# Another split of the mixing product, other orders on all engines, and half of the pooling moved to Pool, in an attention and MLP kernel

**Trace summary.** The page is one execution under the profiler, slowest core; times in us unless marked ns, Lnnn a source line. Parts: engine busy times, 40 slices in busy tenths (PEclk is TensorE's granted clock), DMA queues, the critical chain, the costliest instruction groups (busy, mean ns, idle before and its releaser), DMA issues.

```text
span 726.5 us, 12383 instructions
## 1 busy us (share of the span) xinstructions
PE 717.5 (99%) x5035; PEld 632.7 (87%) x5038; DVE 296.6 (41%) x534; ACT 232.9 (32%) x531; POOL 174.9 (24%) x246
## 2 busy tenths in 40 slices
PE   8899999999999999999999999999999999999998
PEld 4788888988888888888888888888888888888887
DVE  6899984211221122111221122111393756649291
ACT  4677763111201121011210120101282735537270
POOL 7889879960000000000000004343100000000000
PEclk9999999999999999999999999999999999999999
DMA  9866524540000000000000001210001000010101
GB/s 352 282 211 232 214 84 112 137 115 1 1 0 1 1 0 1 1 1 0 1 1 0 1 1 48 68 45 15 0 1 43 10 27 27 1 52 2 53 0 53
DMA packets 17191, 39.87 MB, mean 55 GB/s; under 512 B 2032, under 2 KB 4592, under 8 KB 17136
## 3 DMA queue, kind: packets, MB, share of 16 engines
q1 hardware_dynamic: 17136, 39.09, 16.4%
HBM read 34.35 MB, written 4.72 MB: 54 GB/s over the span
## 4 chain that ended last, share of the span: by engine, by line
PE 98%; DVE 1%; issue 1%; ACT 0%
PE ps L496 28%; PE ps L498 28%; PE ps L497 28%; PE ps L605 3%; PE ps L561 2%; PE ps L512 1%; PE ps L525 1%; PE ps L591 1%; PE ps L665 1%; PE ps L535 1%; PE ps L627 1%; PE ps L572 1%; PE ps L544 1%; PE ps L506 1%; PE ps L577 1%
## 5 line engine op out<-in xcount | busy, mean ns | idle before, releaser
L1034 DVE SCALAR_TENSOR_TENSOR h_lo<-ps,h_hi 128x462 fp32r<-128x462 f32 (+1 forms) x80 | 51.1, 639 | 314.7 <-ACT h_hi L844 314.7
L844 ACT ACTIVATE h_hi<-ps 128x462 fp32r<-128x462 f32 (+1 forms) x80 | 44.5, 557 | 336.8 <-PE ps L498 336.8
L496 PE MATMUL ps<-x_hi,wa_a 128*128 128x462 f32 (+1 forms) x320 | 119.6, 374 | 0.0
L497 PE MATMUL ps<-x_lo,wa_a 128*128 128x462 f32 (+1 forms) x320 | 119.4, 373 | 0.0
L498 PE MATMUL ps<-h_hi,wb 128*128 128x462 f32 (+1 forms) x320 | 119.2, 373 | 0.0
L498 PE MATMUL ps<-x_hi,wa_a 128*128 128x462 f32 (+1 forms) x320 | 119.2, 372 | 0.0
L496 PE MATMUL ps<-h_hi,wb 128*128 128x462 f32 (+1 forms) x320 | 119.1, 372 | 0.0
L497 PE MATMUL ps<-h_lo,wb 128*128 128x462 f32 (+1 forms) x320 | 118.6, 371 | 0.0
L439 POOL CAST wa_a<-stage 128x512 fp32r<-128x512 f32 x16 | 9.8, 614 | 296.1 <-PE ps L498 296.1
L496 PEld LDWEIGHTS ps<-x_hi,wa_a 128*128 128x128 f32 x320 | 60.4, 189 | 7.1
L497 PEld LDWEIGHTS ps<-x_lo,wa_a 128*128 128x128 f32 x320 | 60.5, 189 | 6.8
(11 more groups left out here) (104 smaller groups left out, 1040.1 us busy)
## 6 DMA issues: line engine op xcount, KB each, us to landing
stage<-w_slots SPq DMA_DIRECT2D x48, 256.0 KB, 2.7
qk<-qk_t SPq DMA_DIRECT2D x16, 586.0 KB, 4.7
vg<-v_grp SPq DMA_DIRECT2D x16, 384.0 KB, 5.7
vw<-v_win SPq DMA_DIRECT2D x16, 320.0 KB, 3.0
out_t<-ostage SPq DMA_DIRECT2D x12, 231.0 KB, 2.0
out_t<-ostage SPq DMA_DIRECT2D x4, 230.5 KB, 2.0
out_t<-ostage SPq DMA_DIRECT2D x4, 230.0 KB, 2.1
um<-u_mix SPq DMA_DIRECT2D x1, 320.0 KB, 8.3
```

The source lines that it names most:

```text
L496: t.matmul(dst, w_lo, a_hi, start=start, stop=False)
L497: t.matmul(dst, w_hi, a_lo, start=False, stop=False)
L844: a.activation(h_hi[:, m % 4, 0:TILES[tile]], h_ps(m, TILES[tile]), ACT.Relu).then_inc(hhi_ready, 1)
L1034: v.scalar_tensor_tensor(h_lo[:, m % 4, 0:w], h_ps(m, w), 0.0, h_hi[:, m % 4, 0:w].bitcast(F32), ALU.max, ALU.subtract).then_inc(hlo_ready, 1)
```

**Starting point.**

- median of 3 runs: 728.59 us (728.02 to 728.83)
- the profiled execution, its own time: 728.35 us
- its span in the profile: 726.5 us
- PE busy: 717.5 us (99%)
- DVE busy: 296.6 us (41%)
- ACT busy: 232.9 us (32%)
- POOL busy: 174.9 us (24%)
- granted TensorE clock: 1.0

**Task.**

```python
B, H, S, D = 4, 8, 576, 64          # d_model 512, rank 32, hidden 2048, d_ff 1024
# attention: pooled part (groups of 4 tokens) + local part (band of +-3)
q_d, k_d, v_d = (t.reshape(B, H, S // 4, 4, D).mean(axis=3) for t in (q, k, v))
out = np.repeat(softmax(q_d @ k_d.T / 8) @ v_d, 4, axis=2) \
      + softmax(where(abs(i - j) < 4, q @ k.T / 8, -1e9)) @ v
x = out.transpose(0, 2, 1, 3).reshape(B, S, H * D)
# mixing over tokens, then the first MLP
h = x.transpose(0, 2, 1) @ U @ V                 # U: 576 x 32, V: 32 x 576
u = x + h.transpose(0, 2, 1)
x = u + np.maximum(u @ w_ch1, 0) @ w_ch2
# the second MLP, with a convolution over tokens as its gate
h = np.maximum(x @ w_in, 0)
conv = depthwise_conv(h, conv_w)                 # 3 taps over the tokens
out = (h * sigmoid(conv)) @ w_out
```

**Modification.** The mixing output of a pair is made by two products of 512 and 64 columns, one right after the other, in two different banks of PSUM, in place of two products of 288 columns in the same bank. Queries and keys of pairs 6, 8, 10, 12 and 14 are pooled by Pool in two additions, as pairs 1 and 2 were. The residuals of x for the first tile go from Pool to DVE, two each in iterations 11 and 13. The splits of the first seven weight slots on Pool, and the loads of four of them, come in later iterations. The orders on PE, ACT and DVE are changed around these steps.

```diff
-EARLY = (1, 2)
+BY_POOL = (1, 2, 6, 8, 10, 12, 14)
-SPLIT_AT = (4, 5, 6, 7, 8, 9, 10)
+SPLIT_AT = (5, 7, 9, 11, 13, 14, 15)
...
-        def u_ps(n, s):
-
-            return ps[:, 6 if (n, s) in ((NP - 3, 1), (NP - 2, 0), (NP - 1, 0)) else 4, 0:TN]
+        U_COLS = ((0, 512), (512, SEQ))
+
+        def u_ps(s):
+
+            return ps[:, 4, :] if s == 0 else ps[:, 6, D_AT + GH:D_AT + GH + SEQ - 512]
...
-                if n in (6, 7, 8, 9):
-                    load_stage(n - 2)
+                if n in (8, 10, 12, 14):
+                    load_stage(n // 2)
...  Pool, in the loop over n
                 if n + 1 < NP:
                     pool_values(n + 1)
+                if n >= 1 and n + 2 in BY_POOL:
+                    pool_qk(n + 2)
...
-                if ROUND_AT < n <= ROUND_AT + KC:
-                    residual_x(n - ROUND_AT - 1)
...  PE, local_output(n)
                 if n >= 2:
                     pe.wait_ge(zlo_ready, n - 1)
+                if n >= 3:
+                    pe.wait_ge(u_stored, 2 * (n - 3) + 2)
...  PE, mix_up
+                for s in range(2):
+                    t.matmul(u_ps(s), z4[:, n % 2, :], vm4[:, U_COLS[s][0]:U_COLS[s][1]], start=True,
+                             stop=True).then_inc(u_ready, 1)
...  PE, in the loop over n
                 if n >= 5:
-                    mix_up(n - 5, 0)
+                    mix_up(n - 5)
+                if 5 <= n < NP:
+                    pooled_scores(n)
                 if n >= 2:
                     pooled_transposes(n - 2)
-                if n < NP and n != 2:
+                if n < 5 and n != 2:
                     pooled_scores(n)
...
-                if n >= 5:
-                    mix_up(n - 5, 1)
...  ACT, in the loop over n
-                if 2 <= n < NP + 2:
-                    copy_pooled(n - 2)
+                if not 4 <= n < NP:
+                    if n >= 2:
+                        copy_pooled(n - 2)
...
                 if 4 <= n < NP:
                     local_exponentials(n)
+                    copy_pooled(n - 2)
...  DVE, in the loop over n
                 if n < NP:
                     local_maxima(n)
+                    less_maxima(n)
                 if n == NP:
                     last_reciprocals()
                 if n >= 5:
-                    add_mix(n - 5, 0)
-                if n == 4:
-                    less_maxima(n)
+                    add_mix(n - 5)
                 if n >= 4:
                     residual_z(n - 4)
-                if n < NP and n != 4:
-                    less_maxima(n)
...
                 if n < NP:
                     pooled_maxima(n)
-                if n >= 5:
-                    add_mix(n - 5, 1)
-                if n < NP:
-                    guarded_sums(n)
+                    local_sums(n)
                 if n >= NP:
                     residual_h(0, n - NP)
-                if n < 5:
+                if n + 1 < NP and n + 1 not in BY_POOL:
+                    pool_qk(n + 1)
+                if n < NP:
+                    guards(n)
                     reciprocals(n)
-                    if n + 1 not in EARLY:
-                        pool_qk(n + 1)
-                if 3 <= n < NP + 2:
+                if n >= 3:
                     store_pair(n - 2)
-                if 5 <= n < NP:
-                    reciprocals(n)
-                    if n + 1 < NP:
-                        pool_qk(n + 1)
+                if n in (ROUND_AT + 1, ROUND_AT + 3):
+                    residual_x(0, 0, (n - ROUND_AT - 1, n - ROUND_AT))
```

More of the change, by code:

```diff
@@ L165, in build @@
         qk_pooled = sem("qk_pooled")
-        qk_pooled_early = sem("qk_pooled_early")
+        qk_pooled_by_pool = sem("qk_pooled_by_pool")
         v_halved = sem("v_halved")
@@ L274, in wait_qk_pooled @@
         def wait_qk_pooled(engine, n):
-            if n in EARLY:
-                engine.wait_ge(qk_pooled_early, n)
+            if n in BY_POOL:
+                engine.wait_ge(qk_pooled_by_pool, BY_POOL.index(n) + 1)
             else:
-                engine.wait_ge(qk_pooled, n + 1 if n == 0 else n + 1 - len(EARLY))
+                engine.wait_ge(qk_pooled, n + 1 - sum(m < n for m in BY_POOL))
         block = ctx.enter_context(nc.Block())
@@ L374, in pool_qk @@
                 pool.wait_ge(qk_loaded[r], 16 * (n // RING + 1))
-                if n >= 2:
-                    pool.wait_ge(qk_pooled_early, n - 1)
+                done = BY_POOL.index(n)
+                if done >= 1:
+                    pool.wait_ge(qk_pooled_by_pool, done)
                 tok = qk[:, r, :, FACTOR - 1:FACTOR - 1 + SEQ].rearrange("p a (g f) -> p a g f", f=2)
                 g.tensor_tensor(qk1[:], tok[:, :, :, 0], tok[:, :, :, 1], ALU.add).then_inc(qk_halved, 1)
-                pool.wait_ge(qk_halved, n)
+                pool.wait_ge(qk_halved, done + 1)
                 if n >= 2:
@@ L383, in pool_qk @@
                 g.tensor_tensor(qkd[:, n % 2, :, :], two[:, :, :, 0], two[:, :, :, 1],
-                                ALU.add).then_inc(qk_pooled_early, 1)
+                                ALU.add).then_inc(qk_pooled_by_pool, 1)
             def pool_values(n):
@@ L428, in residual_mix @@
                 pool.wait_ge(vm_made, 2)
[L430 to L434, removed]
             def split_weights(n):
@@ L584, in tokens @@
                 pe.wait_ge(pdt_ready, min(n + 2, NP))
-                if n == NP - 1:
-                    pe.wait_ge(u_stored, 2 * (n - 2) + 1)
-                elif n >= 2:
+                if n >= 2:
                     pe.wait_ge(u_stored, 2 * (n - 2) + 2)
@@ L607, in mix_down, with mix_up @@
                 last.then_inc(z_added, 1)
-            def mix_up(n, s):
+            def mix_up(n):
                 pe.wait_ge(zlo_ready, n + 1)
-                pe.wait_ge(vm_made, 2)
+                if n == 0:
+                    pe.wait_ge(vm_made, 2)
                 if n < NP - 3:
[L613 to L624, removed]
-                else:
-                    pe.wait_ge(u_stored, 2 * (NP - 2) + s + 1)
-                t.matmul(u_ps(n, s), z4[:, n % 2, :], vm4[:, s * TN:(s + 1) * TN], start=True,
-                         stop=True).then_inc(u_ready, 1)
+                    pe.wait_ge(plt_ready, n + 4)
+                elif n < NP - 1:
+                    pe.wait_ge(xq_ready, n + 2)
+                else:
+                    pe.wait_ge(u_stored, 2 * n)
+                for s in range(2):
+                    t.matmul(u_ps(s), z4[:, n % 2, :], vm4[:, U_COLS[s][0]:U_COLS[s][1]], start=True,
+                             stop=True).then_inc(u_ready, 1)
             def hidden(tile, m, ks=range(KC)):
@@ L706, in _ @@
             mix_down(NP - 2)
-            mix_up(NP - 3, 0)
-            mix_up(NP - 3, 1)
+            mix_up(NP - 3)
             hidden(0, 3, (0, 1))
             tokens(NP - 1)
-            mix_up(NP - 2, 0)
             hidden(0, 3, (2, 3))
-            mix_up(NP - 2, 1)
+            mix_up(NP - 2)
             mix_down(NP - 1)
             hidden(0, 4, (0, 1))
-            mix_up(NP - 1, 0)
-            mix_up(NP - 1, 1)
+            mix_up(NP - 1)
             hidden(0, 4, (2, 3))
@@ L969, in pooled_maxima, with local_sums @@
                 v.tensor_reduce(nmaxd, sd, AX_X, ALU.max).then_inc(dmax_ready, 1)
-            def guarded_sums(n):
+            def local_sums(n):
                 dve.wait_ge(lexp_ready, n + 1)
@@ L975, in guarded_sums, with guards @@
                                 ALU.add).then_inc(lsum_ready, 1)
+            def guards(n):
                 dve.wait_ge(lsum_ready, n + 1)
@@ L1015, in residual_z, with add_mix @@
                                 ALU.subtract).then_inc(zlo_ready, 1)
[L1017 to L1021, removed]
+            def add_mix(n):
+                at = n // PAIRS * XB
+                for s, (first, end) in enumerate(U_COLS):
+                    dve.wait_ge(u_ready, 2 * n + s + 1)
+                    tok = xt[:, n % PAIRS, at + first:at + end]
+                    v.tensor_tensor(tok, u_ps(s), tok, ALU.add).then_inc(u_stored, 1)
             def residual_x(tile, rounds, chunks=range(KC)):
@@ L1062, in _ @@
                     pooled_maxima(n)
-                if n >= 5:
-                    add_mix(n - 5, 1)
-                if n < NP:
-                    guarded_sums(n)
+                    local_sums(n)
                 if n >= NP:
                     residual_h(0, n - NP)
-                if n < 5:
+                if n + 1 < NP and n + 1 not in BY_POOL:
+                    pool_qk(n + 1)
+                if n < NP:
+                    guards(n)
                     reciprocals(n)
-                    if n + 1 not in EARLY:
-                        pool_qk(n + 1)
-                if 3 <= n < NP + 2:
+                if n >= 3:
                     store_pair(n - 2)
-                if 5 <= n < NP:
-                    reciprocals(n)
-                    if n + 1 < NP:
-                        pool_qk(n + 1)
```

(11 more changed lines are left out.)

**Effect.** Change in run time: +1.1%.

The changed kernel takes 736.52 us, median of 5 runs (735.79 to 737.63), against 728.09 us of the kernel before: slower, ratio 1.0114, interval 1.0101 to 1.0128. The profiled span goes from 726.5 to 734.4 us. PE is busy 719.6 us (717.5 before), DVE 298.3 us (296.6), POOL 180.7 us (174.9).

What follows compares the result with a forecast made beforehand. PE and DVE were taken as both full in mid attention stage, the last chain running through PE. Of at most 3.0 us saved on PE about half was counted, 1.6 us, giving 727.0 us, range 724.0 to 730.5.

Steps and rivals of the forecast that it cites:

- PE and DVE are both full: Middle of the attention stage, 94 to 103 us: PE busy 8.90 of 9.00 us and DVE 8.84.
- PE pauses for DVE: On the chain that ends last: second mixing product shows 0.33 us where the first shows 0.14, a pair taking 6.57 us.
- the two products cost 0.30 us instead of 0.47: Mixing products on PE: with the issue gone, 0.27 us gained in each of eleven pairs, 3.0 us at most.
- the 0.10 us of issue ahead of the token transposes: On PE, ahead of token transposes that wait for the second add: 0.10 us that may go in each pair.
- the two adds at 0.70 and 0.20 us: Adds of the mixing output on DVE: about as dear as before, 0.70 and 0.20 us against twice 0.45.
- DVE relieved of 6.5 us by five reductions: Five pooling reductions of 1.295 us leave DVE; after the added residuals about 3.9 us of relief remain.
- priced a residual at 0.65 us: Four residuals of 462 columns added to DVE: 0.65 us each, 2.6 us together, estimated from 288 and 384 columns.
- fill what one reduction (1.3 us) had freed: In two light pairs the new residuals on DVE take up the time freed by the pooling that left.
- the overlap: Local output waits for both adds and residual of z; PE waits where DVE still pools, every other pair; 1.6 us gained.
- the strongest way to the other side: Later local output joins PE and DVE in series: about 0.25 us in each of eleven pairs, 731.3 us; slower had chance 0.26.

**Why the prediction was wrong.**

The forecast was 727.0 us (724.0 to 730.5), with faster as the likeliest; the kernel takes 736.5 us against 728.1, slower by 1.14%. Two things cost the time, and each was isolated by runs.

**The main cause is the split of the mixing output into 512 and 64 columns, which puts the large add ahead of what PE waits for.** The local output, PE's next large step, waits for two things on DVE: the add of the 64 columns, which lie in a bank that it writes, and the residual of z, for which it waited before as well. The add of the 512 columns stands ahead of both. Before, one add of 288 columns (0.45 us) stood ahead of the residual, and PE had the second product (0.33 us) to make meanwhile. Now 1.40 us pass from the end of the products to the local output, for which PE has 0.95 us of other work. The kernel before with the split alone took 733.8 us (5.75 us more), with split and new orders together 733.6 us (5.3 more): on balance the new orders cost nothing. When only the add of the 512 columns was moved behind the point that the local output waits for, with the 64 columns first, in the old orders and with the same work on DVE, the time was 728.0 us, that of the kernel before. PE's waits for the residual of z ahead of the local output fell from 6.3 us, in 13 pairs, to none. In the new orders this last step was not tried; there the trace shows the same sequence (products, adds, residual, pause, local output). Nor was the residual of z put ahead of the adds, or the 64 columns in another bank. So what the shared bank alone costs stays open: in every pair it was the residual that ended last.

**The second cause is the four residuals of x on DVE: 4.3 us.** With them back on Pool the kernel took 732.2 us. A residual reads both inputs from SBUF, and beside Pool's instructions it took 1.38 us on the mean, up to 1.69, against 0.63 us in the MLP stage; Pool's normalisation beside it went from 1.26 to 1.57 us on the mean. With an operation of as many columns but one SBUF input in their place, 0.62 us each, the kernel took 733.6 us: 2.9 of the 4.3 us come with the second input and what follows from it, and 1.4 us are left for DVE's time. The residuals were not tried on DVE without the split, so how much of their price hangs on it is not shown.

With the pooling on Pool, 1.45 of the 5.3 us come back, so that in the changed kernel split and orders cost 3.9 us net, about as much as the residuals.

The steps of the prediction:

- It read that PE and DVE are both full, and that PE pauses for DVE, as the second product shows 0.33 us and the first 0.14. Both were full (8.90 and 8.84 of 9.00 us). But the 0.33 us were no wait for a busy DVE: with five poolings given to Pool, and otherwise only the loads and splits of weights later, DVE sat idle 1.07 us ahead of the first add in five pairs, and the second product still took 0.33 us.
- It had the two products cost 0.30 us instead of 0.47, the 0.10 us of issue ahead of the token transposes gone, and the two adds at 0.70 and 0.20 us. That was right: 0.28 us, no issue, and 0.69 and 0.22 us measured. But this gain on PE bought nothing, since the local output then waited for DVE.
- It had DVE relieved of 6.5 us by five reductions. The work did move, but its worth was misjudged: alone it made no difference (728.8 us, ratio 1.0007, interval 0.9998 to 1.0017); on top of the split and the new orders it brought 1.45 us (733.6 to 732.2).
- It priced a residual at 0.65 us, 2.6 us together, and had two of them fill what one reduction (1.3 us) had freed. This term was mis-sized: the estimate came from an add and a subtraction with one input in PSUM, the four took 5.4 us, and each two held DVE for 2.55 and 2.81 us. The price in the end was larger still, since a pause of 2.13 us on PE, its longest, stood behind the second two.
- **The step that failed** is the overlap: about half of the 3.0 us was to be kept, since the local output would wait for both adds and the residual of z only in every other pair, where DVE still pools and comes late. The wait came in all 13 pairs, and not because DVE was late: with the residuals back on Pool it was 0.31 us in most pairs, the same in those that Pool pools and in those that DVE pools. PE had less to do than the adds and the residual of z take, even when DVE began at once.
- It named this as the strongest way to the other side, at 0.25 us in each of eleven pairs and 731.3 us; the split and the orders alone, at 733.6 us, show about 0.4 us in each of 13 pairs. The mechanism was seen and given too small a chance and too small a price, and the price of the residuals came on top of it.

The pause of PE had one more effect. PE was idle for 2.13 us, until 101.36 us, and its granted clock fell behind it (windows after; columns PE, PEld, DVE, ACT, POOL, granted clock):

```profile
100.00:101.40 1.40, 0.04 (x4) 0.07 (x5) 1.34 (x5) 1.08 (x2) 1.32 (x2) 1.00 0.00 0
101.40:103.00 1.60, 1.60 (x47) 1.49 (x48) 1.57 (x3) 1.00 (x5) 0.41 (x1) 0.59 0.00 0
103.00:105.00 2.00, 2.00 (x20) 1.60 (x17) 1.97 (x6) 0.29 (x1) 0.55 (x1) 0.50 0.18 22
```

The local output took 1.30 us there and 0.91 us in an ordinary pair, the pooled output behind it 1.13 against 0.68, the token transposes 1.26 against 0.70: 1.4 us in these three, part of the 4.3. With the one-input operation in place of the residuals the clock stayed at 1.00. The mean granted clock of the changed kernel was 0.995 to 0.998 in all its five runs, against 0.999 to 1.0 in the runs of the kernel before, so the fall does not belong to the profiled one alone.

**What to carry to other kernels.**

A split that is cheaper on TensorE can still lose if it puts more work of another engine ahead of what TensorE waits for next: list what must be done before TensorE can go on, put that first, and the large add behind it. Then compare the length of that path with the work that TensorE has meanwhile, in every iteration, since a free engine does not shorten the path. When an instruction is moved to an engine, price it with its operands where they lie: two inputs from SBUF on VectorE beside a busy GpSimd cost twice the undisturbed time here. And a small wait beside a full engine need not be a wait for it: freeing VectorE alone brought nothing here.

**What the runs showed of the hardware.**

- A VectorE subtraction of 128x462 with two SBUF inputs took 0.63 us in the MLP stage and up to 1.69 us beside Pool's elementwise instructions, which themselves stretched from 1.26 to 1.57 and from 1.00 to 1.26 us on the mean; a one-input instruction of the same size took 0.62 us, and Pool's beside it 1.26 and 1.00. The second residual of a couple ran from 96.70 to 98.39 us and Pool's normalisation from 96.16 to 97.89: it ended 0.50 us after Pool's, near the 0.63 us that it takes alone, as if it had waited for Pool to end (an estimate from these times; not tested). The Trainium skill, "GPSIMD Engine Reference", section "Key points", says that GpSimd shares its SBUF interfaces with VectorE, with contention for VectorE instructions with two SBUF inputs; this trace agrees, 1.38 against 0.63 us.
- After a pause of PE of 2.13 us the granted clock was 0.50, the lower of the two levels (1.2 GHz), from 103 to 105 us, and 0.97 in the stretch from 105 to 107 us. The next longest pause, 1.68 us, left it at 1.00.
